# Subtracting the maxima first, for two score tiles in one pass of 32-row matmuls

**Trace summary.** How to read it: one execution, slowest core, us unless ns; L and a number is a source line. 1 busy time by engine, 2 the same in 40 slices (tenths; PEclk the granted TensorE clock), 3 DMA queues, 4 the chain that set the end, 5 groups by cost and what they waited for, 6 DMA issues and landing times.

```text
span 785.4 us, 17104 instructions
## 1 busy us (share of the span) xinstructions
PE 775.5 (99%) x6333; PEld 647.5 (82%) x6333; DVE 637.3 (81%) x993; ACT 448.3 (57%) x1050; POOL 449.4 (57%) x357
## 2 busy tenths in 40 slices
PE   7999999999999999999999999999999999999998
PEld 5777777787778777777878999899989898999897
DVE  6887888888988889888787888988778888776655
ACT  4676668677778666787944455543355544333431
POOL 3799999999999999998794113311212431131100
PEclk9999999999999999999999999999999999999999
DMA  8676766686666776534412544123355121512212
GB/s 185 144 174 139 155 138 148 151 181 150 136 136 143 159 180 137 122 84 126 112 54 68 134 119 124 55 84 128 87 151 156 55 67 54 175 55 68 62 32 81
DMA packets 119122, 92.47 MB, mean 118 GB/s; under 512 B 78400, under 2 KB 100736, under 8 KB 115456
## 3 DMA queue, kind: packets, MB, share of 16 engines
q1 hardware_dynamic: 118880, 91.32, 47.2%
q10 hardware_dynamic: 160, 0.07, 0.0%
HBM read 78.09 MB, written 13.27 MB: 116 GB/s over the span
## 4 chain that ended last, share of the span: by engine, by line
PE 94%; DVE 4%; issue 1%; ACT 1%; DMA 1%; ACTq 0%; DVEq 0%
PE banks L1453 25%; PE banks L1442 21%; PE banks L839 17%; PE banks L828 15%; PE banks L772 5%; PE banks L826 4%; PE banks L1420 2%; PE banks L855 2%; DVE pm L1175 2%; PE banks L780 1%; DVE acc_end L1121 1%; DMA q_in_rows<-in_q_dram 1%; PE banks L790 0%; PE banks L805 0%; DVE kT L1150 0%
## 5 line engine op out<-in xcount | busy, mean ns | idle before, releaser
L670 POOL TENSOR_TENSOR acc<-acc,pT 128x576 f32<-128x576 f32 x160 | 235.1, 1470 | 23.5 <-POOL acc L670 0.4
L1031 ACT ACTIVATE pT<-banks 128x576 f32<-128x576 f32 x288 | 171.9, 660 | 75.9 <-PE banks L826 70.8
L1453 PE MATMUL banks<-w2f,hT 128*128 128x512 f32 x858 | 213.2, 393 | 0.0
L1453 PEld LDWEIGHTS banks<-w2f,hT 128*128 128x128 f32 x858 | 159.8, 188 | 29.2
L1175 DVE TENSOR_REDUCE pm<-banks 128x2 f32<-128x1024 f32 x128 | 153.5, 1222 | 37.0 <-PE banks L772 35.0
L828 PE MATMUL banks<-qT,kT 64*128 64x288 f32 x1728 | 163.0, 299 | 2.4 <-DVE pm L1175 1.1
L1531 ACT ACTIVATE hT<-mid 128x384 fp32r<-128x384 f32 x88 | 46.1, 524 | 180.5 <-DVE mid L1598 179.9
L828 PEld LDWEIGHTS banks<-qT,kT 64*128 64x128 f32 x1728 | 133.5, 184 | 17.9 <-DVE pm L1175 6.7
L839 PE MATMUL banks<-pT,vn 128*64 128x288 f32 x1152 | 145.9, 407 | 0.0
L447 POOL TENSOR_TENSOR w_sums<-w_stage 128x256 f32<-128x256 f32 x22 | 17.4, 793 | 222.4 <-DMA w_stage<-in_moe_w_ch_dram 222.4
L1598 DVE TENSOR_TENSOR mid<-banks,mid 128x384 f32<-128x384 f32 x154 | 85.5, 555 | 56.8 <-PE banks L1442 51.5
(11 more groups left out here) (133 smaller groups left out, 931.4 us busy)
## 6 DMA issues: line engine op xcount, KB each, us to landing
q_in_rows<-in_q_dram SPq DMA_DIRECT2D x56, 284.0 KB, 4.9
k_in_rows<-in_k_dram SPq DMA_DIRECT2D x56, 284.0 KB, 5.3
w_stage<-in_moe_w_ch_dram SPq DMA_DIRECT2D x24, 512.0 KB, 4.3
w_stage<-in_moe_w_ch_dram SPq DMA_DIRECT2D x48, 256.0 KB, 2.7
vn<-in_v_dram SPq DMA_DIRECT2D x16, 576.0 KB, 4.3
tokens<-xn SPq DMA_DIRECT2D x18, 256.0 KB, 2.6
token_sums<-tokens SPq DMA_DIRECT2D x72, 64.0 KB, 2.6
out_dram<-x SPq DMA_DIRECT2D x15, 256.0 KB, 3.5
```

The lines of the kernel that those rows point to most:

```text
L670: nc.gpsimd.tensor_tensor(total, pT[:, h % 2, 0] if kt == 1 else total, pT[:, h % 2, kt], ALU.add).then_inc(chained, 1)
L1031: nc.scalar.activation(pT[:, h % 2, kt], pair_banks("S", n)[:, :, 0:HW], ACT.Exp, scale=SCALE).then_inc(exp_done, 1)
L1453: last = nc.tensor.matmul(banks[:, k % 2 * (CT // 2) + kk], hT[:, k, a, tokens], w2f[:, (2 * u + k // 2) % 4, b], start=p == 0 and k < 2 a ...
```

**Starting point.**

- time, median of 3 runs: 787.1 us (787.05 to 787.2)
- span of the profiled execution: 785.4 us
- TensorE matmuls (PE) busy: 775.5 us, 99%
- VectorE (DVE) busy: 637.3 us, 81%
- GpSimd (POOL) busy: 449.4 us, 57%
- ScalarE (ACT) busy: 448.3 us, 57%
- share of PE in the chain that ended last: 94%

**Computes.**

```python
q_pool = q.reshape(B, H, S // 2, 2, D).mean(axis=3)        # B 4, H 8, S 1152, D 64
scores = scale * np.matmul(q_pool, k.transpose(0, 1, 3, 2))
scores = scores - np.max(scores, axis=-1, keepdims=True)
attn = np.exp(scores)
attn = attn / (np.sum(attn, axis=-1, keepdims=True) + 1e-09)
attn_out = np.matmul(attn, v)
...
ch = np.maximum(xn @ w_ch1, 0.0) @ w_ch2
return x + ch
```

**Modification.** The fourth term becomes the first. The even tile of each two starts by writing the negated maxima of both tiles into their four banks, by four matmuls on 32 rows each; the three products are then added to them. The maxima are therefore turned into four blocks of 32 rows instead of two of 64. Each even tile waits for the banks and the maxima of both. In the list of the first pair the banks of some steps differ; `PAIR_STEPS` is the same as before.

```diff
-    PAIR_0 = ("M@2 E@1 S@6 S@0 M@4 S@2 S@6 M@0 S@4 M@2 SH@7 E@6 S@4 S@0 M@6 L@4 M@2 S@0 S@6 S@2 M@0 S@6 S@4 M@2 S@6 "
+    PAIR_0 = ("M@2 E@1 S@6 S@0 M@4 S@2 S@6 M@0 S@4 M@2 SH@7 E@6 S@0 M@6 L@4 M@2 S@0 S@6 S@0 S@2 M@6 S@0 S@4 M@2 S@6 "
...
-            mx = sb("mx", [128, 2, DH], f32, at)
+            mx = sb("mx", [128, 2, BLOCK], f32, at)
...
-            ones = sb("ones", [128, 128], f32r, at)
+            minus_ones = sb("minus_ones", [128, 128], f32r, at)
...
             for s in range(2):
-                last = nc.tensor.matmul(dst[s * DH:(s + 1) * DH, 0:128], mx[:, s], ident[:], start=True, stop=True)
+                for g in range(2):
+                    at = s * DH + g * BLOCK
+                    last = nc.tensor.matmul(dst[at:at + BLOCK, 0:128], mx[:, s], ident[:], start=True, stop=True)
             last.then_inc(first_max_turned if kind == "SF" else max_turned, 1)
+
+        def subtract_maxima(pe, n):
+            for m in (n, n + 1):
+                pair_free(pe, "S", m)
+                pe.wait_ge(shift_ready, m // KT + 1)
+            for s in range(2):
+                for g in range(2):
+                    rows = slice(s * DH + g * BLOCK, s * DH + (g + 1) * BLOCK)
+                    c = (n + g) // KT % 2
+                    nc.tensor.matmul(pair_banks("S", n + g)[:, s, 0:HW], minus_ones[rows],
+                                     shT[rows, c * HW:(c + 1) * HW], start=True, stop=False)
 
         def scores(pe, n):
...
-            if kt == 0:
-                pe.wait_ge(shift_ready, h + 1)
...
+            if n % 2 == 0:
+                subtract_maxima(pe, n)
...
-            for a, b in ((0, 0), (0, 1), (1, 0), (None, None)):
+            for a, b in ((0, 0), (0, 1), (1, 0)):
                 for s in range(2):
                     rows = slice(s * DH, (s + 1) * DH)
-                    dst = pair_banks("S", n)[:, s, 0:HW]
-                    if a is None:
-                        last = nc.tensor.matmul(dst, ones[rows], shT[rows, queries], start=False, stop=True)
-                    else:
-                        nc.tensor.matmul(dst, kT[rows, j % 2, a, keys], qT[rows, j % 2, b, queries],
-                                         start=(a, b) == (0, 0), stop=False)
+                    last = nc.tensor.matmul(pair_banks("S", n)[:, s, 0:HW], kT[rows, j % 2, a, keys],
+                                            qT[rows, j % 2, b, queries], start=False, stop=(a, b) == (1, 0))
             last.then_inc(scored, 1)
...
-            pair_free(pe, kind, n)
+            if kind != "S":
+                pair_free(pe, kind, n)
...
-            nc.vector.scalar_tensor_tensor(out=pick[:], in0=ident[:, 0:QT], scalar=-1.0, in1=ident[:, DH:DH + QT],
-                                           op0=ALU.mult, op1=ALU.subtract).then_inc(ones_made, 1)
+            nc.vector.tensor_reduce(pick[:], ident[:].rearrange("p (g r) -> p r g", r=BLOCK)[:, 0:QT], AX.X,
+                                    ALU.add).then_inc(ones_made, 1)
```

More of the change, by code:

```diff
@@ L1216, in attention_vector @@
             nc.vector.memset(tile_ones[:], 0.0).then_inc(zeros_made, 1)
-            nc.vector.memset(ones[:].bitcast(f32), 1.0).then_inc(ones_made, 1)
+            nc.vector.memset(minus_ones[:].bitcast(f32), -1.0).then_inc(ones_made, 1)
             dve.wait_ge(zeros_made, 2)
```

**After the run.** Run time went up by 14.4%.

The change makes the kernel slower: 902.42 us (median of four runs, 898.25 to 915.49) against 787.15 us. The ratio, 1.144 with a 95% interval of 1.139 to 1.149, is that of the three quicker runs (median 898.26), without the profiled one of 915.49 us, whose mean granted TensorE clock is 0.959 against 0.989 in the quickest and 1.000 before.

A forecast was written before the change was run, and what follows sets the result against it. TensorE, 99% busy and in program order, was taken to bound the attention half. 14 middle pairs x 4.0 = 56 us, taken as 53 for overlapping waits, on 787.15 us gave 840 us, range 818 to 858; slower: 93%.

The forecast's parts named there:

- the joint pass: Four small matmuls subtracting two tiles' maxima: taken as four weight loads, 0.2 us, saving 0.6 us a pair.
- the waits: Middle pairs' scores: even tiles wait for the odd tile's banks too; 3.8 us lost a pair, saving included.
- the turning of the maxima: Turning the maxima into 32-row blocks doubles its matmuls: 0.2 us more a pair, from 0.39 us for four.
- The first and the last pair: Pairs outside the 14 middle ones: nearly nothing added.
- waits that overlap: Sum over the middle pairs: waits partly overlap, so 53 us was taken instead of 56.
- the other side: Whole kernel: waits mostly shrink as ACT and VectorE catch up, small matmuls overlap fully, 770 us; faster by over 0.2%: 5%.

**Why the forecast had the direction and missed the size.**

The forecast was 840 us, in a range of 818 to 858; the kernel takes 902.4, and its three quicker runs have a median of 898.3. It forecast a slower kernel for the right reason and missed the size: it counted 53 us where the quicker runs show 111. A middle pair of heads was to lose 4.0 us and lost 7.0. Of the 3.0 us between, 1.75 are the joint pass, taken for a saving of 0.6 us where it costs 1.15; 1.2 are the waits; under 0.1 is the turning of the maxima. The step that failed most is thus the price of the joint pass. The first and the last pair, put at nearly nothing, lost 10.8 and 2.4 us, and the 3 us that the forecast took off for waits that overlap were not there.

**The main cause, as forecast: the joint wait.** When the even tile writes the maxima of both tiles, it must first have the odd tile's PSUM banks, and these are still being read by ScalarE's exponential or VectorE's maximum of one or two steps ago. TensorE takes its steps in order and stands still. With the subtraction put first but done for each tile by itself, 64 rows at a time, the kernel took 787.6 us, the same as before; with the two tiles' subtraction issued together, still 64 rows at a time, it took 873.1 us. The joint wait is therefore 85.5 of the 111.1 us between 787.15 and 898.26.

**The waits were nearly right in place and too small in size.** The forecast followed the steps of one pair: a wait at tiles 2, 4, 6, 8, 14 and 16, and 3.8 us lost with the saving counted in. Counted from tile 0:

| starts after tile 0, us | tile 4 | tile 6 | tile 14 | step behind the scores |
|---|---|---|---|---|
| forecast | 3.9 | 6.3 | 12.5 | 16.2 |
| joint wait, 64 rows, middle pair | 4.3 | 7.0 | 13.8 | 18.0 |
| changed kernel, middle pair | 4.6 | 7.4 | 14.7 | 19.1 |

The waits came at tiles 2, 4, 6, 10, 14 and 16: tile 8 found its banks read, and tile 10 waited 0.32 us for an exponential that the forecast did not name. In the kernel with the joint wait and no 32-row matmul the scores of a middle pair took 5.58 us more than before, where the forecast, without its saving of 0.6 us, counted 4.4 us. It worked with the durations of the exponential, of the maximum and of TensorE's passes, and named no time for TensorE to start again. In the chain of the changed kernel its first matmul starts 0.25 us after the end of the instruction that frees the bank, six times a pair, 1.5 us in all. What the forecast allowed for this is not written down, so how much of the missing 1.2 us it is stays open.

**The joint pass was taken for a saving and is a cost.** The forecast priced it at four weight loads, 0.2 us, against the two passes of 0.13 us that it replaces, a gain of 0.6 us a pair. It left out that the height of the matmuls changes. With 32-row matmuls for each tile by itself and no joint wait at all, the kernel took 889.9 us: 102.6 us more than before for 288 changes to 32 rows and back, 0.36 us each. Doing the 32-row pass twice at each place added only 36.6 us in the quicker of its two runs, 0.13 us a pass; so the price is that of the change, and a 32-row pass itself is as quick as one of 64 rows. The joint pass thus costs 0.36 + 0.13 = 0.49 us in place of 0.26, and would come to 144 x 0.23 = 33 us. Where TensorE has to wait anyway, part of it falls into the wait: a middle pair of the changed kernel loses 6.73 us in its scores, and with 64 rows 5.58, 1.15 less. From the joint pass of tile 10 to that of tile 12, which does not wait, it is 1.33 us with 32 rows and 1.14 with 64, 0.19 more; from tile 4 to tile 6, which waits, 2.75 and 2.68, only 0.07 more. Between the kernels with the joint wait, 32 rows cost 25.1 us more than 64 (898.3 against 873.1), and 23.4 in another order of steps. The Trainium skill says in TensorEngine Tiling (Array Packing), Key Properties, that changing the tiling mode drains TensorE. The trace agrees: a gap of 0.16 us opens before the 32-row loads, and 0.33 us pass from the first of them to the first load of the products. The Trainium skill also has, in TensorE: Matmul & The Clock Gate, Part 3, that matmuls on different row groups run concurrently. That agrees too: 0.33 us is the same for four 32-row matmuls as for two. The concurrency was there; there was one pass each time to earn back a change of mode, and it earns 0.13.

**The first and the last pair were put at nearly nothing.** The first pair's step behind the scores (the values of the first half) starts at 46.33 us instead of 35.50, 10.8 us later. The first pair has the same joint wait, up to 1.59 us at once, and its granted clock was 0.67 from 20 to 46 us. With joint 64-row matmuls the step starts at 42.59 us, at a clock of 0.86 there, and in another such run that kept 1.00 at 40.83. In the last pair the step after its scores (E in the lists, L790 on the timeline) comes 24.75 us after that of the pair before, in place of 22.38, 2.4 more.

**Turning the maxima** was put at 0.2 us a pair; from the step behind the scores to the next pair's first step for the maxima it went from 11.01 to 11.28 us, 0.27 more.

Summed with what was measured, 14 x (6.73 + 0.27) + 10.8 + 2.4 = 111 us, which makes 898 us; the quickest run took 898.3. So close a fit is in part luck, since the 10.8 us of the first pair come from the run of 915.5 us and its lower clock. The other runs, at a lower granted clock, took longer, and the median of all four is 902.4. The way by which the forecast would have been wrong on the other side, waits that shrink because ScalarE and VectorE catch up, did not happen: ScalarE's idle time before the exponentials went from 75.9 to 195.6 us, VectorE's before the maxima from 37.0 to 149.8, since each of them starts only when TensorE has written the tile, and TensorE only when they have read the one before.

**What to carry to other kernels.**

Work on one engine that serves two tiles at once also asks for both tiles' buffers at once; count the buffers in flight before merging, and follow the list step by step, with the restart time of the waiting engine at each wait. A small pass in another matmul shape is not priced by its own columns: price the change of shape there and back, 0.36 us here against a pass of 0.13. By these two numbers a change of shape would have to save three passes each time to pay; no run here did that.

**What the runs showed of the hardware.**

Alternating between 64-row and 32-row matmuls cost 0.36 us for the way there and back, while four 32-row matmuls, or two, took the same 0.33 us up to the next load.

From the end of an exponential, or of a reduction, to the first matmul that waited for it, 0.25 us passed, all six times in the chain of a middle pair of the changed kernel.

The granted clock of TensorE fell in a kernel that had kept it at 1.000. In the changed kernel's profiled execution (window us, length, PE busy and instructions, granted clock, DMA share, GB/s):

```profile
56.00:61.00 5.00, 3.22 (x36) 1.00 0.99 215
61.00:68.00 7.00, 6.46 (x44) 0.50 0.65 152
68.00:75.00 7.00, 5.87 (x54) 0.77 0.32 60
75.00:86.00 11.00, 10.29 (x115) 1.00 0.10 27
```

After a stretch in which TensorE stood still for more than a third of the time, the clock was at 1.2 GHz for some 10 us, to about 71 us (a tile's six products took 1.08 us there and 0.67 at 2.4 GHz), then back at 2.4. It did so in some pairs and not in others with the same waits, and differently from run to run; why, the traces do not show. The runs of the changed kernel scatter by 17 us in the order of their granted clocks (0.989, 0.975, 0.959), where those of the kernel before stay within 2.1.
